# Projection groups in token order, the loop turned between projections and tiles

**Trace summary.** The page is one execution under the profiler, slowest core; times in us unless marked ns, Lnnn a source line. Parts: engine busy times, 40 slices in busy tenths (PEclk is TensorE's granted clock), DMA queues, the critical chain, the costliest instruction groups (busy, mean ns, idle before and its releaser), DMA issues.

```text
span 781.2 us, 17400 instructions
## 1 busy us (share of the span) xinstructions
PE 718.9 (92%) x6320; PEld 665.1 (85%) x6320; DVE 473.8 (61%) x1181; ACT 297.6 (38%) x773; POOL 167.5 (21%) x240
## 2 busy tenths in 40 slices
PE   6779897999998898999999889899999998989998
PEld 5559787999998887899989878799989897879998
DVE  6866875467563688447565478744665558854322
ACT  1124785221212487422211358722112147852211
POOL 6965594100000013300000002421000000331000
PEclk9999999999999999999999999999999999999999
DMA  9996000032633300003533400000533030000000
GB/s 141 171 291 128 1 2 1 1 62 42 100 45 65 82 1 2 1 1 62 82 63 65 100 24 1 2 1 21 82 42 62 2 102 0 2 2 1 21 21 21
DMA packets 120158, 37.43 MB, mean 48 GB/s; under 512 B 114897, under 2 KB 115681, under 8 KB 120065
## 3 DMA queue, kind: packets, MB, share of 16 engines
q1 hardware_dynamic: 116320, 26.36, 21.7%
q0 software_dynamic: 3744, 9.85, 4.1%
HBM read 25.17 MB, written 4.72 MB: 38 GB/s over the span
## 4 chain that ended last, share of the span: by engine, by line
PE 70%; DVE 9%; issue 8%; ACT 4%; POOL 4%; DVEq 0%; ACTq 0%; POOLq 0%
PE psum L1111 19%; PE psum L1125 19%; PE psum L1013 6%; PE psum L1016 3%; PE psum L1050 3%; PE psum L952 3%; PE psum L1086 2%; PE psum L968 2%; PE psum L932 2%; DVE x_all L714 2%; PE psum L1066 2%; ACT x_all L593 2%; PE psum L1033 1%; DVE nm L833 1%; PE psum L1095 1%
## 5 line engine op out<-in xcount | busy, mean ns | idle before, releaser
L1111 PE MATMUL psum<-qk,w 128*128 128x256 f32 x1296 | 184.5, 286 | 0.0
L1125 PE MATMUL psum<-w,qk 128*128 128x384 f32 x864 | 179.1, 344 | 3.0 <-ACT share L593 2.3
L1111 PEld LDWEIGHTS psum<-qk,w 128*128 128x128 f32 x1296 | 168.2, 188 | 3.0 <-issue 1.2
L879 DVE SCALAR_TENSOR_TENSOR qk<-psum,qk 128x256 fp32r<-128x256 f32 x144 | 60.7, 422 | 150.2 <-ACT qk L678 150.1
L1125 PEld LDWEIGHTS psum<-w,qk 128*128 128x128 f32 x864 | 144.9, 188 | 7.8 <-DVE qk L879 3.1
L678 ACT ACTIVATE qk<-psum 128x256 fp32r<-128x256 f32 x144 | 55.3, 384 | 233.8 <-PE psum L1111 233.8
L714 DVE TENSOR_TENSOR x_all<-psum,x_all 128x512 fp32r<-128x512 f32 (+3 forms) x152 | 75.4, 510 | 26.9 <-ACT x_all L593 25.9
L593 ACT ACTIVATE x_all<-psum 128x512 fp32r<-128x512 f32 (+3 forms) x152 | 65.7, 454 | 43.1 <-PE psum L980 26.4
L714 DVE TENSOR_TENSOR qk<-psum,qk 64x384 fp32r<-64x384 f32 (+1 forms) x88 | 48.9, 556 | 43.5 <-ACT qk L593 42.8
L1066 PE MATMUL psum<-x_all,vh 128*128 128x256 f32 (+1 forms) x384 | 66.0, 294 | 4.5 <-ACT share L593 4.0
L638 ACT ACTIVATE px<-psum,nm 128x640 f32<-128x640 f32 (+2 forms) x96 | 60.9, 635 | 20.6 <-DVE nm L833 19.5
(11 more groups left out here) (123 smaller groups left out, 986.1 us busy)
## 6 DMA issues: line engine op xcount, KB each, us to landing
q_swap<-qk SPq DMA_DIRECT2D x32, 192.0 KB, 3.5
ld<-in_alpha_dram SPq DMA_DIRECT2D x24, 192.0 KB, 3.3
ld<-in_q_dram SPq DMA_DIRECT2D x24, 192.0 KB, 4.1
ld<-in_k_dram SPq DMA_DIRECT2D x24, 192.0 KB, 4.6
w_in<-in_moe_w_ch_dram POOLq DMA_DIRECT2D x6, 768.0 KB, 11.1
out_dram<-x_wide POOLq DMA_DIRECT2D x18, 192.0 KB, 2.2
ldv<-in_v_dram SPq DMA_DIRECT2D x24, 96.0 KB, 4.2
ldv<-in_v_dram SPq DMA_DIRECT2D x24, 64.0 KB, 3.5
```

The source lines that it names most:

```text
L879: vec.scalar_tensor_tensor(hid(m)[:, LO, :], bank(B_UP[m % 2], MT), 0.0, hid(m)[:, HI, :].bitcast(fp32), ALU.max, ALU.subtract)\
L1111: ins = mm(bank(B_UP[m % 2], MT), w1[:, wa, kt, f * P:(f + 1) * P], xnt[:, xa, kt, c0:c0 + MT], start=kt == 0 and wa == xa == HI, stop=kt ...
L1125: ins = mm(bank(B_ACC[t], DM), hid(m)[:, ha, t * P:(t + 1) * P], w2[:, wa, f, :], start=f == 0 and ha == wa == HI, stop=f == FT - 1 and wa ...
```

**Old kernel.**

| | before |
|---|---|
| median of three runs | 785.27 us (784.71 to 786.38) |
| profiled execution, own time | 783.06 us |
| its span in the profile | 781.2 us |
| TensorE matmul busy | 718.9 us, 92% |
| VectorE busy | 473.8 us, 61% |
| ScalarE busy | 297.6 us, 38% |
| GpSimd busy | 167.5 us, 21% |
| mean granted TensorE clock | 0.989 |

**Computes.**

```
for t in range(S):                                   # linear attention
    state = alpha[:, :, t, :, None] * state + k_t v_t^T
    y[:, :, t] = q_t state
x = y with heads joined to 384 columns
logits = x @ w_gate; two experts per token, softmax weights w
for e in range(E):                                   # attention experts
    q, k, v = x @ wq[e], x @ wk[e], x @ wv[e]        # 768 x 384 @ 384 x 64
    a = softmax(causal(scale * q @ k.T))
    out += w[e] * (a @ v @ wo[e])
xn = layernorm(out) * g_ln
return out + relu(xn @ w_ch1) @ w_ch2
```

**Modification.** The groups are reordered: q and k of both pairs and v of three chunks for tokens 0 to 383 (seven groups), then q, v and k for tokens 384 to 767. In the first pass groups 0 and 1 are placed among the last steps of the linear attention, with banks of their own. The loop now turns behind ("exp", 1): the body is TILED, the woven MLP, and then BEGIN (the projections, the first two score tiles) of the next batch. The swapped copy of q is made by halves of 384 tokens with a semaphore for each pair, the gate's steps are put closer together, and the weights' loads and splits are reordered (v ahead of o, the MLP's loads behind the split of k).

```diff
-    GROUPS = ([(0, ep, tg) for ep in range(EP) for tg in range(NG)] + [(2, c, 0) for c in range(NC)]
-              + [(1, ep, tg) for ep in range(EP) for tg in range(NG)])
+    GROUPS = []
+    for tg in range(NG):
+        chunks = [(2, c, 0) for c in range(tg * (NC // NG), (tg + 1) * (NC // NG))]
+        pairs_q, pairs_k = [(0, ep, tg) for ep in range(EP)], [(1, ep, tg) for ep in range(EP)]
+        GROUPS += pairs_q + pairs_k + chunks if tg == 0 else pairs_q + chunks + pairs_k
+    EARLY = len(GROUPS) // NG
     PROJ = len(GROUPS)
-    V_FROM, K_FROM = EP * NG, EP * NG + NC
+    V_FROM = GROUPS.index((2, 0, 0))
+    V_TO = GROUPS.index((2, NC - 1, 0)) + 1
+    K_TO = GROUPS.index((1, 0, NG - 1)) + 1
...
-    B_PROJ = (4, 5, 6, 7)
+    B_PROJ, B_EARLY = (4, 6, 7, 5), (0, 1, 2)
...
         MIXTURE.append(("project", n))
-        if n == PROJ - 2:
+        if n == K_TO - 1:
             MIXTURE += [("scores", 0), ("scores", 1), ("exp", 0)]
     MIXTURE += [("exp", 1)]
...
-        MIXTURE.insert(at + 2 * i, ("gate", i))
+        MIXTURE.insert(at + i + i // 2, ("gate", i))
...
+    at = MIXTURE.index(("exp", 1)) + 1
+    BEGIN, TILED = MIXTURE[:at], MIXTURE[at:]
+    OPENING = list(LINEAR_ALONE)
+    for early, behind in ((0, ("scale", NC - 1)), (1, ("lscores", NC - 1))):
+        OPENING.insert(OPENING.index(behind) + 1, BEGIN[early])
+    OPENING += BEGIN[2:]
...
             def swap_q(b):
-                for x in range(EP):
-                    sp.wait_ge(s["proj_lo"], b * PROJ + NG * (x + 1))
+                for n, (w, x, tg) in enumerate(GROUPS):
+                    if w != 0:
+                        continue
+                    sp.wait_ge(s["proj_lo"], b * PROJ + n + 1)
+                    at = slice(tg * GT, (tg + 1) * GT)
...
             pool.wait_ge(s["ld1"], 2 * 16)
             load_raw(pool, raw_q, wq, "raw_q")
             load_raw(pool, raw_k, wk, "raw_k")
+            pool.wait_ge(s["raw_q"], IN_RAW)
+            g.tensor_scalar(raw_q, raw_q, SCALE, None, ALU.mult).then_inc(s["raw_scaled"], 1)
+            load_raw(pool, raw_v, wv, "raw_v")
+            load_raw(pool, raw_v, w_gate, "raw_gate")
             pool.dma_start(raw_o, wo.rearrange("e h d -> (e h) d").rearrange("(t p) d -> p t d", p=P))\
...
-            pool.wait_ge(s["kT_done"], NC // 2)
-            for i in range(len(PIECES)):
-                fetch(i)
...
             raw_low(RAW_K, wqk_s[:, 1, :, :, :], raw_k)
+            for i in range(len(PIECES)):
+                fetch(i)
+            raw_low(RAW_V, wvg_s, raw_v)
             raw_low(RAW_O, wo_s, raw_o)
-            raw_low(RAW_V, wvg_s, raw_v)
...
             def mixture(step, n, b, first=False):
                 if step == "project":
                     if n == 0:
-                        pe.wait_ge(s["xt_lo"], b * NC + NC)
                         pe.wait_ge(s["raw_split"], RAW_K)
+                        pe.wait_ge(s["xt_lo"], b * NC + NC // NG)
+                    if first and n < EARLY:
+                        if n == 0:
+                            pe.wait_ge(s["scan_done"], NC)
+                        elif n == 1:
+                            pe.wait_ge(s["kq_done"], NC)
+                        elif n >= 3:
+                            pe.wait_ge(s["proj_lo"], n - 2)
+                    elif n == 0:
+                        pe.wait_ge(s["kq_done"], b * NC + NC)
+                    elif n == 1:
+                        pe.wait_ge(s["fin_done"], b * NC)
...
                 elif step == "scores":
                     e, i = tile_at(n)
                     if n == 0:
-                        pe.wait_ge(s["proj_lo"], b * PROJ + K_FROM + NG)
-                        pe.wait_ge(s["q_swapped"], (b + 1) * 4 * EP * 16)
+                        pe.wait_ge(s["proj_lo"], b * PROJ + K_TO)
+                    if n % (2 * E) in (0, E) and n < 2 * E:
+                        pe.wait_ge(s[f"q_swapped{e // 2}"], (b + 1) * 4 * NG * 16)
...
             def body(b, last):
-                for step, n in MIXTURE:
+                for step, n in TILED:
                     mixture(step, n, b)
                 for step, n in woven(not last):
...
+                if not last:
+                    for step, n in BEGIN:
+                        mixture(step, n, b + 1)
```

More of the change, by code:

```diff
@@ L174, in build_program, with proj_bank @@
             MIXTURE.append(("weights", n // 4))
-    at = MIXTURE.index(("project", K_FROM - 1)) + 1
+    at = MIXTURE.index(("project", V_TO - 1)) + 1
     for i in range(GATE_STEPS + 1):
-        MIXTURE.insert(at + 2 * i, ("gate", i))
+        MIXTURE.insert(at + i + i // 2, ("gate", i))
     assert ("weights", 0) in MIXTURE[at + 2 * GATE_STEPS + 1:]
+    at = MIXTURE.index(("exp", 1)) + 1
[4 more added lines that the diff above has]
+    OPENING += BEGIN[2:]
+    assert BEGIN[:EARLY] == [("project", n) for n in range(EARLY)]
+    def proj_bank(n, first):
+        return B_EARLY[n % 3] if first and n < EARLY else B_PROJ[n % 4]
     TAIL = NORM
@@ L241, in build_program @@
             raw_k = raw[:, 768:1536].rearrange("p (t c) -> p t c", t=KD)
-            raw_v = raw[:, 4 * T:4 * T + KD * VG].rearrange("p (t c) -> p t c", t=KD)
-            raw_o = raw[:, 4000:4000 + EP * DM].rearrange("p (t c) -> p t c", t=EP)
+            raw_v = raw[:, 4 * T + GT:7 * T + GT].rearrange("p (t c) -> p t c", t=KD)[:, :, 0:VG]
+            raw_o = raw[:, 2 * T + GT:4 * T + GT].rearrange("p (t c) -> p t c", t=EP)[:, :, 0:DM]
         qk = sb("qk", [P, 2, E, T], fp32r)
@@ L268, in build_program @@
         qs_fs = fs[:, 1536:2048].rearrange("p (n t) -> p n t", n=NP)
-        qs_x1 = x1_wide[:, 0, :].rearrange("p (n t) -> p n t", n=NP)
+        qs_x1 = x1_wide[:, NC - 1, :].rearrange("p (n t) -> p n t", n=NP)
         def qs(c, banks):
@@ L327, in tiles @@
             return psum[:, n, 0:KD * P].rearrange("p (k t) -> p k t", k=KD)
-        names = """la0 la1 ld0 ld1 q_swapped ldv0 ldv1 ldv2 w1_in w2_in g_in out_dma out_last x1_free pads_set consts_set raw_q raw_k raw_v raw_gate raw_o raw_scaled raw_hi raw_split
+        names = """la0 la1 ld0 ld1 q_swapped0 q_swapped1 ldv0 ldv1 ldv2 w1_in w2_in g_in out_dma out_last x1_free pads_set consts_set raw_q raw_k raw_v raw_gate raw_o raw_scaled raw_hi raw_split
             w_scaled w_hi w_split aT_done qT_done kT_done prod_done scan_done end_done end_kept kq_done knT_done kn_done sc_done sc_masked
@@ L344, in build_program @@
         W_1 = KD
-        RAW_Q, RAW_K, RAW_O, RAW_V = range(1, 5)
+        RAW_Q, RAW_K, RAW_V, RAW_O = range(1, 5)
         IN_RAW, IN_GATE = 16 * (H + E), 16 * (H + 1)
@@ L394, in swap_q @@
                             to, fr = slice(HD * half, HD * half + HD), slice(HD * (1 - half), HD * (2 - half))
-                            sp.dma_start(q_swap[x][to, a, :].bitcast(fp32), qk[fr, 0, 2 * x + a, :].bitcast(fp32))\
-                                .then_inc(s["q_swapped"], 16)
+                            sp.dma_start(q_swap[x][to, a, at].bitcast(fp32), qk[fr, 0, 2 * x + a, at].bitcast(fp32))\
+                                .then_inc(s[f"q_swapped{x}"], 16)
             def ahead(b, c, wraps, first=False):
@@ L609, in linear, with mixture @@
                     copy(xt[:, HI, :, c * P:(c + 1) * P], tiles(banks["y"])).then_inc(s["xt_hi"], 1)
-            def mixture(step, n, b):
+            def mixture(step, n, b, first=False):
                 if step == "project":
@@ L617, in mixture @@
                             rows = slice(HD * odd, HD * odd + HD)
-                            ins = copy(qk[rows, w, 2 * x + odd, tg * GT:(tg + 1) * GT], psum[rows, B_PROJ[n % 4], 0:GT])
+                            ins = copy(qk[rows, w, 2 * x + odd, tg * GT:(tg + 1) * GT], psum[rows, proj_bank(n, first), 0:GT])
                     else:
@@ L622, in mixture @@
                         ins = copy(v_high[:, x, :, :, :],
-                                   bank(B_PROJ[n % 4], E * HD).rearrange("p (k a d) -> p k a d", k=EP, a=2))
+                                   bank(proj_bank(n, first), E * HD).rearrange("p (k a d) -> p k a d", k=EP, a=2))
                     ins.then_inc(s["proj_hi"], 1)
@@ L678, in mlp @@
                     a.activation(hid(m)[:, HI, :], bank(B_UP[m % 2], MT), ACT.Relu).then_inc(s["hid_hi"], 1)
-            for step, c in LINEAR_ALONE:
+            for step, c in OPENING:
                 linear(step, c, 0, ALONE)
-                if (step, c) == ("y", 3):
+                mixture(step, c, 0, True)
+                if (step, c) == ("y", 2):
                     act.wait_ge(s["raw_scaled"], 1)
@@ L687, in _ @@
                     copy(wqk_s[:, 1, HI, :, :], raw_k).then_inc(s["raw_hi"], 1)
+                elif (step, c) == ("y", 3):
+                    act.wait_ge(s["raw_v"], IN_RAW)
+                    act.wait_ge(s["raw_gate"], IN_GATE)
+                    copy(wvg_s[:, HI, :, :], raw_v).then_inc(s["raw_hi"], 1)
                 elif (step, c) == ("y", 4):
@@ L690, in _ @@
```

(21 more changed lines are left out.)

**Estimate beforehand.** The prediction took TensorE, 92% busy, to bound the kernel, with its work unchanged. Its terms, -4.5 + 6.5 - 0.5, summed to +1.5 us, or 786.8 us, with a range of 781.5 to 791 us.

**Effect.** The edit cost 1.4% of the run time.

| | before | after |
|---|---|---|
| median | 785.0 us (6 runs) | 797.17 us (6 runs, 793.87 to 799.42) |
| ratio | | 1.0138, 95% interval 1.0112 to 1.0163 |
| span of the profiled execution | 781.2 us | 793.0 us |
| TensorE matmul busy | 718.9 us | 725.8 us |
| mean granted TensorE clock | 0.989 | 0.972 |

The change makes the kernel slower by 1.4%. The matmuls are the same 6,320; of the 11.8 us between the two spans 6.9 us are matmuls that took longer and the other 4.9 us are more idle time.

A forecast was written before the change was run, and what follows sets the result against it.

The forecast's parts named there:

- The opening: Start of the kernel: two of four projection groups move into TensorE's waits ahead of two y steps; 4.5 us off.
- the swapped q: Swap of q's second half starts later, but five groups and the bare wait lie ahead of its reader; counted as nothing.
- The wait ahead of tile 0: Start of the tiles, four batches: k's group directly ahead leaves ScalarE's and VectorE's work bare; 1.6 us more each, +6.5 us.
- the time moves by its idle stretches: Whole kernel: TensorE's work stays as it is, so only its idle time, in three places, changes the time.
- The turn: Loop's turn moved behind the last k group, where 4.4 us of TensorE stalls partly hide; net gain of 0.5 us.

**Why the prediction was wrong.**

The forecast was 786.8 us, 1.5 us slower than before, from three terms: -4.5 us in the opening, +6.5 us ahead of score tile 0, -0.5 us for the moved turn. The kernel took 797.17 us. The direction was right, the size was off by a factor of eight.

**The main cause.** The change makes TensorE idle at the start of a batch's tiles for two reasons, and behind both its matmuls run at half clock. One is the loop's turn, which now falls where every tile passes from TensorE to ScalarE to VectorE and back: at each of two turns VectorE stood still for 2.8 to 3.0 us and ScalarE for 1.7 and 1.5 to 1.7 us, and first turned tile to first weights took 20.8 us where it takes 16.9 to 17.1 us without a turn. The other is the wait for k ahead of tile 0, 2.3 us where it was 0.7. With the turn alone put back the kernel took 787.1 us; with a group between k and tile 0 alone, 788.5 us; with both, 780.8 us, 0.990 of the kernel before. So the turn's place is worth 10.0 us alone and 7.7 us with the group there, and the group 8.7 us alone and 6.3 us with the turn put back; the whole loss was 12.2 us in the first runs and 9.6 us when both kernels ran again beside each other. By an estimate from the 4.4 us that TensorE idled at the two turns before, some 2.2 us of the turn's share belong to there being one turn left and not two.

**The opening (-4.5 us): mechanism right, three sizes off that nearly cancel, by luck.** Two projection groups were to fill TensorE's waits at the end of the linear attention, and they did: the group ahead of tile 0 ended 8.4 us earlier than before, 1.9 us of which came from loads that landed earlier and not from the moved groups. But the forecast counted nothing for the swapped q, since five groups lie ahead of its reader. This failed in the first batch: the swap by halves was sixteen issues on SyncE and not eight, 0.6 us each, behind loads that had held its queue, and tile 0 waited 4.7 us for them, where it had waited 0.8 us before and the forecast had 2.3 us for k. From tile 0 to the first turned tile another 2.0 us went by, most of it in matmuls at half clock. The net in the trace is -2.4 us; the forecast's own sum for the stretch was -4.5 + 1.6, or -2.9 us. In the other five traces with the sixteen issues the wait for the swap was 4.9, 4.2, 3.5 and 2.4 us and once none, so it hangs on when the loads get through.

**The wait ahead of tile 0 (+6.5 us): its length right, its price too small.** The forecast saw that k's high and low part, made by ScalarE and VectorE, would lie bare ahead of tile 0. The wait was forecast at 2.3 us and measured 2.33 us in the three later batches; in the first the swap came last. The forecast priced a wait by its length, 1.6 us more a batch (four times that is 6.4 us, put as 6.5). For the three batches that is 4.8 us, but moving a group between took 8.7 us off, and 6.3 us with the turn put back. Filling the wait with twelve matmuls of no use, which lets tile 0 start no earlier, took 5.3 us off: that part was the clock. The step that failed is "the time moves by its idle stretches": 6.9 of the 11.8 us between the spans are longer matmuls.

**The turn (-0.5 us): this step was wrong.** The forecast gave TensorE its 4.4 us of stalls back and kept a net gain of 0.5, so it let the turns of ScalarE and VectorE at the new place cost some 3.9 us, a price that it worked out from no row. TensorE's own stall did vanish in the change, from 4.4 us to 0.3. But the two others' stalls lie here on the path of the tile; in the trace of the kernel before neither has any idle time released by "issue" among its waits, for where that loop turns ScalarE waited 6.15 us for TensorE, and VectorE 4.85 us for ScalarE, anyway. By the trace the stretch behind a turn lost 8.4 us in two, for 4.4 us of stalls given up, and more followed behind it: putting the turn back took 10.0 us off, where the forecast had a gain of 0.5 us for moving it. The Trainium skill's page "Advanced Engine Details and Errata", under "Control Flow Timing", gives a branch some 51 ns and a compare-and-branch some 108 ns. What a turn cost here was far more than those instructions: 1.05 and 1.36 us on TensorE before and 3.00 us on VectorE after.

**The clock, left out altogether.** The mean granted clock was 0.989 before and 0.972 after in the two profiles, and 0.980 to 0.991 before and 0.966 to 0.974 after over all executions measured. By an estimate from the two means TensorE was at its lower level for 17 us before and 44 us after. The stretch of 12 us at the start of batch 1's tiles ran at 1.00 before and at 0.78 after, where the two levels are 2.4 and 1.2 GHz, and TensorE had idled 2.3 us ahead of it and 2.9 us in its course. The bare wait was not followed by half clock every time: in the trace of the change batch 3 kept full clock behind it, with 25.9 us from first projection to first turned tile where batches 1 and 2 took 27.3. The Trainium skill's page "TensorE: Matmul & The Clock Gate", under "Loop structure matters more than you think", says that the loop nest determines whether matmuls stay at full clock. The traces agree in so far as the same 6,320 matmuls in another order lost clock, with 0.79 us for a 512-column matmul behind the wait and 0.49 us once the same wait was filled.

**What stays open.** Moving the turn alone in the kernel before gave a ratio of 1.0021 (0.999 to 1.0052), though its stretch behind a turn also grew by 3.4 us; putting it back in the change gave 10 us. With the turn moved in the kernel before, VectorE stood still for 1.8 us and not 2.8 to 3.0, and ScalarE once and not twice; why was not tried. The two idle stretches in a row and the clock behind them are a likely further reason, since undoing both gave 16 us and not the sum of 18.7, but how the half clock divides between them wasn't settled. The gate's closer steps may hold up the second exp: TensorE waits for it, 0.9 to 1.0 us at the longest, in every variant with them, where the kernel before had up to 0.6 us. That was not tried by itself. Nor was the swap by halves or the new order of the weights' loads.

**What to carry to other kernels.**

In these traces a loop's turn stalled TensorE, ScalarE and VectorE, each for itself, so put it where the engines off the critical path are waiting anyway and not where work passes between them in short steps; look for the idle time released by "issue" on each engine, not on the bottleneck alone. When groups are reordered, ask of each consumer which group it waits for and what now lies between the two: one independent group there was worth 6 to 9 us. Count the issues on a queue when a transfer is split: here twice as many at the same 0.6 us each held up the reader. Price an idle stretch of TensorE by the matmuls behind it as well as by its length.

**What the runs showed of the hardware.**

- A turn of a loop cost each engine differently: on TensorE 1.05 and 1.36 us at the projections before, 0 to 0.3 us behind the last k group in the change, but 1.0 us there in the kernel before with its turn moved and 2.2 us once in the change with a group between k and tile 0; on VectorE 1.8 us in the kernel before with its turn moved, 2.8 to 3.0 us in the change; on ScalarE one stall of 1.4 us in the former and two of 1.5 to 1.7 us in the latter.
- Twelve matmuls without use, 2.27 us of TensorE's time in each of three batches, made the kernel 5.3 us faster.
- SyncE took 0.6 us for each issue of the swap, of 96 KB after as of 192 KB before; sixteen in a row were 10.2 us, and each of them landed some 2.2 us after its issue.
